# Rows 0 to 2 of the first block's triangular inverses are computed on GpSimd instead of VectorE

## What was changed

In block 0 only, rows 0 to 2 of all inverses are updated by GpSimd, with one product and one sum for each k from 1 to 30 (at most 3 rows times 31 - k elements per partition), each step waiting for the one before through a new semaphore `rows_chain`. VectorE starts its two chains at row 3: for k up to 3 it has nothing, for k = 4 one chain. Its chain has 111 links instead of 123, and before the transpose it waits for GpSimd's 60 links too. The start of TensorE's fillers stays at 44 links before the end.

```diff
+POOL_ROWS = 3
+VCHAIN_FIRST = 4 + 2 + 4 * (SUB - 3 - POOL_ROWS) + 1
+PCHAIN = 2 * (SUB - 2)
...
+            def first_rows():
+
+                pool.wait_ge(vchain, 4)
+                for k in range(1, SUB - 1):
+                    width, below = min(k, POOL_ROWS), SUB - 1 - k
+                    run = prod[:, 256:256 + width * below].rearrange("p (j t) -> p j t", t=below)
+                    rest = inv_lane[:, 0:width, k + 1:]
+                    if k > 1:
+                        pool.wait_ge(rows_chain, 2 * k - 2)
+                    nc.gpsimd.tensor_tensor(run, inv_lane[:, 0:width, k].unsqueeze(2).to_broadcast([P, width, below]),
+                                            g_lane[:, k, k + 1:].unsqueeze(1).to_broadcast([P, width, below]),
+                                            ALU.mult).then_inc(rows_chain, 1)
+                    pool.wait_ge(rows_chain, 2 * k - 1)
+                    nc.gpsimd.tensor_tensor(rest, rest, run, ALU.add).then_inc(rows_chain, 1)
+
             for s in range(AHEAD):
                 split_low(s)
+            first_rows()
             layers(0, 2)
...
                         below = SUB - 1 - k
-                        parts = [slice(n, k, 2) for n in range(min(k, 2))]
+                        start = POOL_ROWS if it == 0 else 0
+                        parts = [slice(start + n, k, 2) for n in range(max(min(k - start, 2), 0))]
...
                 if (stage, i) == ("inverse", 0):
 
-                    linked(VCHAIN - 1, it)
-                    assert count[0] == VCHAIN - 1, count
+                    if it == 0:
+                        dve.wait_ge(rows_chain, PCHAIN)
+                    assert count[0] == (VCHAIN if it else VCHAIN_FIRST) - 1, count
+                    linked(count[0], it)
                     link(nc.vector.transpose(inv_src, inv_lane[:].rearrange("p j t -> p t j")))
...
                 if (stage, i) == ("solve", (0, HALVES[0])):
                     pe.wait_ge(consts_pool, CONSTS_POOL)
-                    pe.wait_ge(vchain, VCHAIN - 44)
+                    pe.wait_ge(vchain, VCHAIN_FIRST - 44)
```

More of the change, by code:

```diff
@@ L293, with chain_before @@
 VCHAIN = 4 + 2 + 4 * (SUB - 3) + 1
+POOL_ROWS = 3
+VCHAIN_FIRST = 4 + 2 + 4 * (SUB - 3 - POOL_ROWS) + 1
+PCHAIN = 2 * (SUB - 2)
+def chain_before(it):
+    return 0 if it == 0 else VCHAIN_FIRST + (it - 1) * VCHAIN
 def delta_rule_and_two_mlps(nc, k_tok, k_t, v_tok, q_t, beta_lane, w_in, w_out, w_parts, y_out):
@@ L364, in delta_rule_and_two_mlps @@
         vchain = sem("vchain")
+        rows_chain = sem("rows_chain")
         inv_src_ready = sem("inv_src_ready")
@@ L704, in linked @@
             def linked(n, it):
-                dve.wait_ge(vchain, it * VCHAIN + n)
+                dve.wait_ge(vchain, chain_before(it) + n)
             def norms(i, it):
@@ L815, in attention @@
                 if (stage, i) == ("inverse", 0):
-                    linked(VCHAIN - 1, it)
-                    assert count[0] == VCHAIN - 1, count
+                    if it == 0:
+                        dve.wait_ge(rows_chain, PCHAIN)
+                    assert count[0] == (VCHAIN if it else VCHAIN_FIRST) - 1, count
+                    linked(count[0], it)
                     link(nc.vector.transpose(inv_src, inv_lane[:].rearrange("p j t -> p t j")))
                 if (stage, i) == ("inverse", 1):
-                    linked(VCHAIN, it)
+                    linked(count[0], it)
                     dve.wait_ge(beta_tok_ready, it + 1)
```

## The computation

```python
# B, H, S, D = 4, 8, 768, 48
for t in range(S):                     # per batch and head
    y[t]  = q[t] @ state
    v_old = k_n[t] @ state             # k_n: keys of unit length
    state = state + beta[t] * outer(k_n[t], v[t] - v_old)
x = y.transpose(0, 2, 1, 3).reshape(3072, 384)
h = x @ w_in                           # 384 -> 2048
x = where(h > 0, h, exp(min(h, 0)) - 1) @ w_out
h = x @ w_in2
out = (h * sigmoid(1.702 * h)) @ w_out2
```

## Baseline

| what | value |
|---|---|
| time, median of 3 | 1016.64 us |
| time of the profiled execution | 1016.9 us |
| its span | 1015.2 us |
| TensorE busy | 976.9 us (96%) |
| VectorE busy | 625.0 us (62%) |
| ScalarE busy | 486.7 us (48%) |
| GpSimd busy | 65.5 us (6%), 38 instructions |
| GpSimd's subtraction of 128x768 (L560), shortest / median / longest of 16 | 1.810 / 1.843 / 2.778 us |
| from 20 to 36 us: TensorE busy, VectorE busy | 0.00 us, 15.56 us |
| chain that ended last: share of TensorE, VectorE | 88%, 7% |

### Profiler output for the unedited kernel

How to read it: one execution, slowest core, us unless ns; L and a number is a source line. 1 busy time by engine, 2 the same in 40 slices (tenths; PEclk the granted TensorE clock), 3 DMA queues, 4 the chain that set the end, 5 groups by cost and what they waited for, 6 DMA issues and landing times.

```text
span 1015.2 us, 23263 instructions
## 1 busy us (share of the span) xinstructions
PE 976.9 (96%) x9598; PEld 795.2 (78%) x9598; DVE 625.0 (62%) x1512; ACT 486.7 (48%) x760; POOL 65.5 (6%) x38
## 2 busy tenths in 40 slices
PE   5599989899999999999999999999999999999998
PEld 4477868678788877788878788878778878888887
DVE  6957789544687743667754668753568754433433
ACT  5346655653554453464443465353365454344422
POOL 4002200330010000020000020000020000000000
PEclk7699999999999999999999999999999999999999
DMA  9036767767675754775754767665766565577662
GB/s 316 33 87 229 263 225 265 244 216 231 194 197 161 225 156 135 224 216 156 243 157 120 251 201 192 185 184 140 222 201 196 165 168 153 141 220 199 188 197 67
DMA packets 71016, 191.93 MB, mean 189 GB/s; under 512 B 8192, under 2 KB 16384, under 8 KB 69376
## 3 DMA queue, kind: packets, MB, share of 16 engines
q1 hardware_dynamic: 70912, 190.44, 61.7%
HBM read 160.53 MB, written 29.88 MB: 188 GB/s over the span
## 4 chain that ended last, share of the span: by engine, by line
PE 88%; DVE 7%; ACT 2%; issue 2%; DMA 1%; ACTq 0%; SPq 0%; DVEq 0%
PE y_ps L1130 37%; PE h_ps L1111 36%; PE slot L1071 3%; PE slot L956 2%; PE slot L1040 1%; PE slot L1024 1%; PE y_ps L940 1%; DVE lanes L808 1%; DVE inv_lane L814 1%; PE slot L1050 1%; ACT w_hl L641 1%; PE slot L959 1%; PE slot L1081 1%; DVE w_hl L874 1%; DVE u_sb L846 1%
## 5 line engine op out<-in xcount | busy, mean ns | idle before, releaser
L1130 PE MATMUL y_ps<-g_hi,w_hl 128*128 128x512 f32 x1152 | 365.0, 398 | 1.9 <-DVE g_lo L899 1.9
L1111 PE MATMUL h_ps<-x_hi,w_hl 128*128 128x512 f32 x1152 | 357.2, 394 | 3.3 <-DVE g_sb L885 2.4
L1111 PEld LDWEIGHTS h_ps<-x_hi,w_hl 128*128 128x128 f32 x1152 | 212.6, 188 | 48.7 <-issue 5.3
L1130 PEld LDWEIGHTS y_ps<-g_hi,w_hl 128*128 128x128 f32 x1152 | 211.4, 188 | 48.5 <-DVE g_lo L899 2.5
L657 ACT CAST g_hi<-g_sb 128x512 fp32r<-128x512 f32 x192 | 119.5, 622 | 264.1 <-DVE g_sb L890 146.8
L1130 PE MATMUL y_ps<-g_lo,w_hl 128*128 128x512 f32 x576 | 225.1, 391 | 0.0
L1111 PE MATMUL h_ps<-x_lo,w_hl 128*128 128x512 f32 x576 | 221.1, 391 | 0.0
L899 DVE TENSOR_TENSOR g_lo<-g_sb,g_hi 128x512 fp32r<-128x512 f32 x192 | 132.8, 692 | 103.3 <-ACT g_hi L657 101.8
L890 DVE TENSOR_TENSOR g_sb<-h_ps,e_sb 128x512 f32<-128x512 f32 x96 | 66.0, 688 | 106.9 <-ACT e_sb L652 105.8
L1130 PEld LDWEIGHTS y_ps<-g_lo,w_hl 128*128 128x128 f32 x576 | 108.5, 188 | 23.6
L1111 PEld LDWEIGHTS h_ps<-x_lo,w_hl 128*128 128x128 f32 x576 | 108.2, 188 | 22.7
(11 more groups left out here) (127 smaller groups left out, 828.8 us busy)
## 6 DMA issues: line engine op xcount, KB each, us to landing
w_hl<-w_parts SPq DMA_DIRECT2D x320, 384.0 KB, 3.3
w_parts<-w_hl SPq DMA_DIRECT2D x32, 768.0 KB, 4.7
kq_t<-k_t SPq DMA_DIRECT2D x6, 1024.0 KB, 6.6
w_raw<-w_in SPq DMA_DIRECT2D x32, 192.0 KB, 2.6
w_raw<-w_out SPq DMA_DIRECT2D x32, 192.0 KB, 3.4
kq_t<-q_t SPq DMA_DIRECT2D x6, 1024.0 KB, 6.5
v_sb<-v_tok SPq DMA_DIRECT2D x6, 768.0 KB, 5.9
k_sb<-k_tok SPq DMA_DIRECT2D x6, 768.0 KB, 6.5
```

What stands on the lines that cost most here:

```text
L1111: last = nc.tensor.matmul(h_ps[s % 2][:], w_hl[:, 0, ring, w, c * P:(c + 1) * P], x[:, m, c, :], start=(c, n) == order[0], stop=(c, n) == ...
L1130: last = nc.tensor.matmul(y_ps[c][:], w_hl[:, 1, ring, w, cols], g[:, g_buffer(s), :], start=f == 0 and n == 0, stop=f == FC - 1 and n == 2)
```

## A guess before measuring

VectorE was taken to set the prologue's pace, with TensorE busy 96% of the span behind it. VectorE's saving, GpSimd's chain and blocking put the first solve 4.5 us later, all lost at the end: 1021.1 us, range 1014.5 to 1027.5.

## Timing with the edit

About level: a run takes 0.38% more time than it did.

The kernel with the change takes 1020.3 us (median of 6 runs, 1018.82 to 1021.0), the kernel before 1016.43 us (6 runs, 1015.9 to 1016.98). The ratio is 1.0038, 95% interval 1.0028 to 1.0048: 3.9 us slower, a little less than the forecast 1021.1. The profiled execution of the changed kernel has a span of 1019.2 us, 4.0 more than before.

What follows compares the result with a forecast made beforehand.

Steps and rivals of the forecast that it cites:

- 1.3 us of slack behind the fillers: Before the first solve: the fillers end last, leaving about 1.3 us of slack behind them for the inverse.
- the blocking between the engines: In block 0's loops: VectorE and GpSimd instructions reading two SBUF operands each wait until the other's is over.
- VectorE's saving: VectorE's column loop, 19.2 us: losing 12 of 118 instructions and 1306 of 4960 elements saves 1.9 to 5.0, taken as 3.2.
- The size of the blocking: In block 0: about 9 of GpSimd's 18.3 us exclude VectorE, so the two need 25 us, ending near 48.4.
- GpSimd's own pace: GpSimd's 60 dependent steps: 6.3 us for 2612 elements plus 12 for start and semaphore; alone it ends near 41.7.
- the end loses what the prologue loses: After the prologue: its loss reaches the kernel's end, since TensorE is busy 96% of the span behind it.
- The way to the other side: In block 0: no blocking, first solve 2.1 us earlier, 1014.5 us; chance of over 0.2% faster 0.2.

## Review

### Why the prediction was right, and where its terms were off

The forecast was 1021.1 us, slower, and the kernel took 1020.3, 3.9 us (ratio 1.0038, interval 1.0028 to 1.0048) more than before. The main cause is that the first block's inverse is finished 3.3 us later. Its transpose now waits for 60 dependent GpSimd steps that end at 45.80 us, where VectorE alone had made all rows by 42.5. Of the chain's 22.31 us, 20.61 are GpSimd's own: that is what it takes with VectorE's loop left out. That pace alone eats the whole gain: without blocking the transpose still started 1.4 us late (44.05 for 42.63), which the 1.3 us of slack behind the fillers nearly hide. The loss is made by the blocking between the engines and by TensorE's half clock after it ran out of fillers. Of the 3.5 us by which the first step of the first MLP comes later than before, 0.2 are left with both removed (one operand of VectorE in PSUM, and 24 fillers in place of 20), the blocking adds about 2.0, and the half clock 1.3 more.

- That VectorE's saving is paid for by blocking was right. VectorE's loop takes 15.57 us with GpSimd's rows left out (15.9 forecast) and 19.91 beside GpSimd. With the source rows and the products in PSUM, so that each loop instruction of VectorE reads one operand from SBUF, the two run side by side in 15.27 and 20.58 us.
- The size of the blocking was the step that failed. The forecast let 9 us of GpSimd's work exclude VectorE, one after the other, so that both would end 25 us after their start, at 48.4. GpSimd's chain was lengthened by 1.7 us (20.61 to 22.31) and VectorE's by 4.3. Only the 1.7 were on the path: VectorE was done at 43.36 us and waited 2.5 us for GpSimd. A GpSimd step of 3 elements still takes 0.28 us, so most of a step is not its elements; that VectorE uses that time is read from the rows and was not tested apart.
- GpSimd's own pace was set too low: 18.3 us forecast, 20.61 measured. The estimate of 0.2 us per step for start and semaphore, which no row gave, was short: 0.28 with 3 elements. The 2.4 ns per element, from one long instruction, were high: 1.5 to 1.8 measured. This error of +2.3 us and the blocking's of -5.0 (1.7 for 6.7) partly offset each other, and the chain ended at 45.8, 2.6 us before the forecast 48.4.
- The forecast named 1.3 us of slack behind the fillers, and it was there: a transpose 3.3 us late moved the first solve by 2.0, not by the 4.5 forecast.
- A term was missing. TensorE ran out of fillers at 47.4 and waited 2.85 us; then its granted clock was 0.50 from 51 to 54 us, and the first solve took 2.04 us for 1.42 and the filler behind it 1.22 for 0.70. The prologue lost 1.5 of its 3.5 us behind the start of that solve. With 24 fillers in place of 20 the first solve was as late, but ran at full clock, and the first MLP step came 1.3 us earlier.
- So that the forecast time came within 1 us is in part luck. The first solve was forecast 4.5 us late and was 2.0 late; the missing half clock and 0.5 us more on the way to the end made up for most of the difference.
- That the end loses what the prologue loses held for the changed kernel, with 3.5 us of lag at 78 us and 4.0 at the end, but not closely in the others. In the traces the lag behind the kernel before went from 2.2 to 0.5 us with 24 fillers, from 1.2 to 2.4 with one operand in PSUM, and from -4.5 to -3.0 with GpSimd's rows left out. Pauses of TensorE that nothing in the profile releases account for most of that: one near 391 us, of 0 to 1.7 us, and one near 565 to 570 us, of 1.0 and 1.2, that only the last two have. Their cause was not found.
- The way to the other side that the forecast gave, no blocking and 2.1 us gained, was tried as far as the blocking goes: without it the first solve starts at 48.42 us, where it started at 48.23 before. With 24 fillers in place of 20 besides, the kernel takes 1016.06 us against 1016.44 (ratio 0.9996, interval 0.9986 to 1.0005): no loss and no measurable gain, as 60 steps at GpSimd's pace end no earlier than VectorE alone did.

The Trainium skill, "SBUF — State Buffer", section "Who interferes with whom", says that a VectorE instruction with two SBUF inputs contends with a GpSimd instruction that reads SBUF, and that one with at most one SBUF input, outside VectorE's two-port modes, does not; the 19.91 us that fall to 15.27 agree with both halves.

### What to carry to other kernels

A chain of small dependent steps was priced here by the step more than by the element: moving a quarter of the elements left GpSimd with 60 steps at 0.28 us or more, 20.6 us in all, longer than VectorE's whole loop had been (19.1). Before giving work to GpSimd beside VectorE, look at whether VectorE's instructions read two SBUF operands at that time. Here they did, and both paid (4.3 and 1.7 us), and one operand in PSUM took the cost away. When the end of a prologue moves, move the end of its fillers with it: here that was worth 1.3 us. And check how much of a gain or loss early in a kernel is still there at its end; here it changed by up to 1.7 us on the way.

### What the runs showed of the hardware that was not expected

- The two engines fell into step without a semaphore: one GpSimd step to one pair of VectorE instructions, every 0.44 us near 31 us, where GpSimd alone needs about 0.38 and VectorE alone 0.34 per pair.
- The blocking goes both ways, but VectorE pays more of it: 4.3 us on its 15.6, against 1.7 on GpSimd's 20.6.
- VectorE's loop was no slower with the source rows and the products in PSUM (15.27 us) than in SBUF (15.57).
- TensorE's granted clock fell after some idle times, and not with the first work behind them: after 2.85 us idle it was 0.50 from 51 to 54 us, and the first solve took 2.04 us; after 2.62 the solve still took 1.42, then the clock was 0.50 from 50 to 53 us and the filler behind it took 1.09 instead of 0.70; after 1.15 and 0.61 it stayed at 1.00.
- The time of the same 20 fillers depended on when the granted clock rose: 11.85 us in the kernel before (0.50 from 36 to 42 us), 10.82 with the change (0.62) and 10.49 with GpSimd's rows left out (0.95, with a start 3.2 us earlier).
